# Decay scan caps and chunk ends moved to GpSimd, second-half masks gated on the next pair's keys

### What is the reference?

```python
# q, k, v, f_logit: (4, 8, 768, 48)
def _attn_ref(q, k, v, f_logit):
    f = 1.0 / (1.0 + np.exp(-f_logit))
    state = np.zeros((B, H, D, D), dtype=np.float32)
    for t in range(S):
        state = f[:, :, t, :, None] * state + np.einsum('bhd,bhe->bhde', k[:, :, t], v[:, :, t])
        y[:, :, t] = np.einsum('bhd,bhde->bhe', q[:, :, t], state)
    return y

def reference(...):
    x = attention(...)              # as (4, 768, 384)
    x = _moe_ref(x, ...)            # theta = x @ w_theta; mixing of x*cos, x*sin over tokens; channel net
    return _moe2_ref(x, ...)        # gated network with a spatial product
```

### Which lines change?

The six-column copy into the caps moves from VectorE to GpSimd. The chunk ends, which ScalarE made as exp(-sum) of the chunks' last sums, are now copied by GpSimd out of `w_dn`, which holds the same values. GpSimd's masks of one pair now also wait for the scaled keys of the next pair. The waits that protect the buffers move along. The order of functions on GpSimd is new.

```diff
@@ -282,7 +282,7 @@
 
         @block.gpsimd
         def _(pool):
-            for c in (a_sb, top_done):
+            for c in (a_sb, top_done, starts_done, ends_done):
                 c.open(pool)
             mixer["pool"](pool)
             for i in range(2):
@@ -305,6 +305,27 @@
             pool.memset(half_pi[:, :], HALF_PI).then_inc(const_ready, 1)
             pool.memset(eps[:, :], EPS).then_inc(const_ready, 1)
 
+            def chunk_starts(p, b):
+                i = b % 2
+                pool.wait_ge(ln_done.h, ln_done.at(p, 1))
+                if first(p):
+                    pool.wait_ge(cap_set, 2)
+                pool.wait_ge(cs_done.h, cs_done.at(p.back(2), 1))
+                pool.sem_inc(waits_passed, 1)
+                pool.tensor_copy(view(cap[i], 0, [[CHUNK, NCHUNK]]), view(csum[i], 0, [[CHUNK, NCHUNK]]))\
+                    .then_inc(starts_done.h, 1)
+
+            def chunk_ends(p, b):
+
+                i = b % 2
+                if first(p):
+                    pool.wait_ge(rest_cleared, ENDS_CLEARED)
+                pool.wait_ge(w_done.h, w_done.at(p, 1))
+                pool.wait_ge(st_sb.h, st_sb.at(p.back(2), 1))
+                pool.sem_inc(waits_passed, 1)
+                pool.tensor_copy(view(ends[i], 0, [[NCHUNK, HDIM], [1, NCHUNK - 1]]),
+                                 view(w_dn[i], CHUNK - 1, [[0, HDIM], [CHUNK, NCHUNK - 1]])).then_inc(ends_done.h, 1)
+
             def sum_tops(p, b):
                 pool.wait_ge(cs_done.h, cs_done.at(p, 1))
                 pool.sem_inc(waits_passed, 1)
@@ -312,6 +333,8 @@
                     .then_inc(top_done.h, 1)
 
             def mask_scores(p, b):
+                if not last_pair(p):
+                    pool.wait_ge(k_done.h, k_done.at(p.back(-1), 1))
                 for hd in range(2):
                     pool.wait_ge(a_out.h, a_out.at(p, hd + 1))
 
@@ -320,12 +343,12 @@
                     pool.affine_select(out=group, in_=group, compare_op=ALU.is_ge, fill=0.0, base=0,
                                        pattern=[[0, 3], [1, CHUNK]], channel_multiplier=-1).then_inc(a_sb.h, 1)
 
-            pipeline(pool, [(sum_tops, 2), (mask_scores, 3)])
+            pipeline(pool, [(chunk_ends, 3), (chunk_starts, 1), (sum_tops, 2), (mask_scores, 3)])
 
         @block.scalar
         def _(act):
             m = mixer["scalar"](act)
-            for c in (a_out, lg_done, ln_done, w_done, ends_done, kt_sb, y_sbd):
+            for c in (a_out, lg_done, ln_done, w_done, kt_sb, y_sbd):
                 c.open(act)
             m["open"]()
 
@@ -336,7 +359,6 @@
                 act.wait_ge(f_kept.h, f_kept.at(p, 1))
 
                 act.wait_ge(w_done.h, w_done.at(p.back(2), 2))
-                act.wait_ge(ends_done.h, ends_done.at(p.back(2), 1))
                 act.wait_ge(top_done.h, top_done.at(p.back(2), 1))
                 act.activation(csum[i][:, :], f_raw[i][:, :], ACT.Exp, scale=-1.0).then_inc(lg_done.h, 1)
                 act.wait_ge(lg_done.h, lg_done.at(p, 1))
@@ -347,16 +369,8 @@
                 act.wait_ge(cs_done.h, cs_done.at(p, 1))
 
                 act.wait_ge(q_done.h, q_done.at(p.back(2), 1))
+                act.wait_ge(ends_done.h, ends_done.at(p.back(2), 1))
                 act.activation(w_dn[i][:, :], csum[i][:, :], ACT.Exp, scale=-1.0).then_inc(w_done.h, 1)
-
-            def chunk_ends(p, b):
-
-                if first(p):
-                    act.wait_ge(rest_cleared, ENDS_CLEARED)
-                act.wait_ge(st_sb.h, st_sb.at(p.back(2), 1))
-                act.activation(view(ends[b % 2], 0, [[NCHUNK, HDIM], [1, NCHUNK - 1]]),
-                               view(csum[b % 2], CHUNK - 1, [[0, HDIM], [CHUNK, NCHUNK - 1]]), ACT.Exp, scale=-1.0)\
-                   .then_inc(ends_done.h, 1)
 
             def growths(p, b):
                 i = b % 2
@@ -403,7 +417,7 @@
                     act.wait_ge(const_ready, 7)
                     m["first_z"]()
 
-            pipeline(act, [(neg_logs, 1), (keys_out, 3), (theta_hi, 2), (decays, 2), (growths, 2), (scores_copy, 3), (chunk_ends, 2),
+            pipeline(act, [(neg_logs, 1), (keys_out, 3), (theta_hi, 2), (decays, 2), (growths, 2), (scores_copy, 3),
                            (first_turns, 3), (first_z, 4), (y_out(0), 4), (y_out(1), 4), (first_x, 2)])
 
         @block.tensor
@@ -515,7 +529,7 @@
         @block.vector
         def _(dve):
             m = mixer["vector"](dve)
-            for c in (f_kept, starts_done, cs_done, q_done, k_done, a_masked, st_sb):
+            for c in (f_kept, cs_done, q_done, k_done, a_masked, st_sb):
                 c.open(dve)
             for i in range(2):
                 dve.memset(k_raw[i][:, :], 0.0).then_inc(cleared["k"], 1)
@@ -541,9 +555,6 @@
                 dve.wait_ge(ln_done.h, ln_done.at(p, 1))
                 if first(p):
                     dve.wait_ge(cap_set, 2)
-                dve.wait_ge(cs_done.h, cs_done.at(p.back(2), 1))
-                dve.tensor_copy(view(cap[i], 0, [[CHUNK, NCHUNK]]), view(csum[i], 0, [[CHUNK, NCHUNK]]))\
-                   .then_inc(starts_done.h, 1)
                 dve.wait_ge(starts_done.h, starts_done.at(p, 1))
                 dve.tensor_tensor_scan(csum[i][:, :], csum[i][:, :], cap[i][:, :], 0.0, ALU.add, ALU.min)\
                    .then_inc(cs_done.h, 1)
```

### What did one profiled run look like?

The page is one execution under the profiler, slowest core; times in us unless marked ns, Lnnn a source line. Parts: engine busy times, 40 slices in busy tenths (PEclk is TensorE's granted clock), DMA queues, the critical chain, the costliest instruction groups (busy, mean ns, idle before and its releaser), DMA issues.

```text
span 601.0 us, 11881 instructions
## 1 busy us (share of the span) xinstructions
PE 574.9 (96%) x4226; PEld 554.1 (92%) x4226; DVE 366.5 (61%) x614; ACT 290.1 (48%) x509; POOL 35.9 (6%) x66
## 2 busy tenths in 40 slices
PE   0898999999999999999999999999999999999997
PEld 0787888899999999999999999999999999999996
DVE  6899999777695557446754686556055705570250
ACT  5699999666553334424443536125222522262111
POOL 3223333100000000000000000000000000000000
PEclk9999999999999999999999999999999999999999
DMA  8988989477011230112023550200120010001102
GB/s 169 206 237 255 254 254 301 127 248 253 13 40 41 67 97 35 63 58 75 13 106 104 238 172 2 79 1 1 65 93 1 0 52 26 1 1 40 39 1 81
DMA packets 31113, 58.74 MB, mean 98 GB/s; under 512 B 3680, under 2 KB 23136, under 8 KB 30688
## 3 DMA queue, kind: packets, MB, share of 16 engines
q1 hardware_dynamic: 31072, 58.21, 31.7%
HBM read 44.04 MB, written 14.16 MB: 97 GB/s over the span
## 4 chain that ended last, share of the span: by engine, by line
PE 74%; DVE 3%; issue 2%; ACT 1%; DVEq 0%; ACTq 0%
PE gate_ps L1074 17%; PE theta_bank L1074 11%; PE ringc L1074 11%; PE small_ps L1074 10%; PE mix_ps L1540 8%; PE mix_ps L1545 8%; PE mix_ps L1541 8%; PE small_ps L1504 1%; PE mix_ps L1074 1%; DVE stats L2072 1%; DVE w_lo L79 0%; ACT v L1930 0%; DVE x L1738 0%; DVE vn L2090 0%; ACT w_hi L74 0%
## 5 line engine op out<-in xcount | busy, mean ns | idle before, releaser
L1540 PE MATMUL mix_ps<-w_hi,z_hi 128*128 128x384 f32 x288 | 98.7, 343 | 0.0
L1541 PE MATMUL mix_ps<-w_lo,z_hi 128*128 128x384 f32 x288 | 96.7, 336 | 0.0
L1545 PE MATMUL mix_ps<-w_hi,z_lo 128*128 128x384 f32 x288 | 73.6, 337 | 0.0
L1074 PE MATMUL gate_ps<-w_hi,w_lo 128*128 128x384 f32 x192 | 64.3, 335 | 0.0
L1074 PE MATMUL gate_ps<-w_hi 128*128 128x384 f32 x192 | 64.3, 335 | 0.0
L1074 PE MATMUL gate_ps<-w_lo,w_hi 128*128 128x384 f32 x192 | 64.2, 335 | 0.0
L74 ACT ACTIVATE g_hi<-gate 128x384 fp32r<-128x384 f32 x32 | 16.8, 526 | 81.6 <-DVE gate L2122 81.6
L2118 DVE TENSOR_TENSOR gate<-gate_ps,b_all 128x384 f32<-128x384 f32 x32 | 17.8, 557 | 62.5 <-PE gate_ps L1074 62.5
L1540 PEld LDWEIGHTS mix_ps<-w_hi,z_hi 128*128 128x128 f32 x288 | 54.2, 188 | 0.1
L1541 PEld LDWEIGHTS mix_ps<-w_lo,z_hi 128*128 128x128 f32 x288 | 54.3, 188 | 0.0
L1545 PEld LDWEIGHTS mix_ps<-w_hi,z_lo 128*128 128x128 f32 x288 | 51.9, 188 | 0.3 <-DVE z_lo L79 0.3
(11 more groups left out here) (161 smaller groups left out, 1402.2 us busy)
## 6 DMA issues: line engine op xcount, KB each, us to landing
f_raw<-in_fT_dram SPq DMA_DIRECT2D x32, 144.0 KB, 3.6
k_raw<-in_kT_dram SPq DMA_DIRECT2D x32, 144.0 KB, 3.2
q_raw<-in_qT_dram SPq DMA_DIRECT2D x32, 144.0 KB, 3.8
v_raw<-in_vC_dram SPq DMA_DIRECT2D x16, 288.0 KB, 4.3
xT<-y_sb SPq DMA_DIRECT2D x32, 144.0 KB, 3.5
xt<-xT SPq DMA_DIRECT2D x8, 576.0 KB, 4.1
w_raw<-in_wB_dram SPq DMA_DIRECT2D x6, 768.0 KB, 5.9
u<-xT SPq DMA_DIRECT2D x8, 576.0 KB, 5.0
```

What stands on the lines that cost most here:

```text
L1074: done = pe.matmul(out, a, b, start=(first and n == 0), stop=(last and n == len(terms) - 1))
L1540: pe.matmul(out, z, w_hi[:, weights_of[r]], start=(s == 0 and r == 0), stop=False)
L1541: pe.matmul(out, z, w_lo[:, weights_of[r]], start=False, stop=False)
L1545: last = pe.matmul(out, part(z_lo[i], r * DMODEL + d * 128, 128), w_hi[:, weights_of[r]], start=False, stop=(s == ST - 1 and r == 1))
```

### How long did it take before?

| | |
|---|---|
| time, median of 3 runs | 602.51 us (601.45 to 603.58) |
| the profiled execution's own time | 602.97 us |
| its span | 601.0 us |
| PE busy in the span | 574.9 us (96%) |
| DVE busy | 366.5 us (61%) |
| ACT busy | 290.1 us (48%) |
| POOL busy | 35.9 us (6%), 66 instructions |

### What was expected?

The prediction took VectorE to bound the attention stage, with ScalarE and TensorE close behind. 15 pairs at 0.28 us give 4.2 us, so 602.5 - 4.2 = 598.3 us, range 596.5 to 601.6.

### Faster or slower?

About level: a run takes 0.44% less time than it did.

| | before | after |
|---|---|---|
| time, median | 602.58 us (600.85 to 604.03, 22 runs) | 599.77 us (597.14 to 602.26, 22 runs) |
| ratio to before | | 0.9956, 95% interval 0.9945 to 0.9967 |
| span of the profiled execution | 601.0 us | 598.7 us |

The change makes the kernel 0.44% faster, 0.33 to 0.55%: 2.65 us by the ratio.

The account below looks back on a forecast made before the run.

Parts of the forecast that it names:

- VectorE sets the pace: Attention stage: VectorE never idles in a pair of 5.79 us and would need 5.46 us after the change.
- TensorE stands close behind: Attention stage: TensorE needs about 5.4 us a pair, so 0.28 us a pair is counted rather than 0.33.
- the copy's slot: VectorE, ahead of the decay scan: copy into the caps starts at 75.86, scan at 76.19; removing it saves 0.33 us.
- ScalarE close behind: Attention stage: without the chunk ends, 0.63 us a pair, ScalarE needs at most about 5.2 us a pair.
- The masks, started behind the keys: GpSimd: masks start at 81.1 instead of 80.10, end near 82.9, roughly 1 us before TensorE needs them.
- The way to the other side: GpSimd's masks stretch state and decay scans by 0.4 us or more a pair, or come late: about 605 us; slower 0.06.
- 15 pairs at 0.28 us give 4.2 us: Whole attention stage, pipeline's fill and drain left out: the pairs' gain of 4.2 us passes whole to the end.

### Why was the prediction right in direction and pace, and too high in size?

The prediction was 598.3 us, 4.2 us less than before; measured were 599.77 us and, by the ratio of 0.9956, 2.65 us less. The main cause of the gain is the six-column copy into the caps, which left VectorE. With only that moved and the rest of the kernel as before, it took 0.9965 of the time before (0.9948 to 0.9983), where the whole change took 0.9956 (0.9945 to 0.9967).

**VectorE sets the pace, and a pair gets about 0.3 us shorter.** Right. The scan followed the scan in 5.79 us before and does so in 5.49 us after. The forecast was that VectorE needs 5.46 us, and that 0.28 of the 0.33 us comes through because TensorE stands close behind; it is 0.30. TensorE was busy for 19.62 us of 20 (18.90 before), VectorE for 19.88.

**What the copy's slot was made of.** The prediction took 0.33 us, from the copy's start to the scan's, as the price of the copy. About half of it was a wait: the copy took 0.30 us with GpSimd's second mask still running, and 0.14 us, in a slot of 0.18, in the one later pair in which the masks had ended 0.2 us ahead of it. A copy taken away does not take such a wait along. With the caps alone moved, the decay scan met the same mask and took 1.88 us instead of the 1.73 that it takes in that kernel with no mask in its way: the 0.15 us of the wait came back, and the pace was 5.58 us; it was 5.43 in a step without the mask. The gate takes this wait off VectorE: it starts the masks behind the keys, so that the second one is ready 0.08 us after the decay scan has begun, and it is the mask that waits. Against the 0.15 us gained stand 0.05 us of a new meeting, that of the moved cap copy with VectorE's clamp of the decay logits (0.60 us instead of 0.55), which leaves 5.58 - 0.15 + 0.05 = 5.48; measured is 5.49. So the copy's full slot was to be had only with the gate, and the prediction's sum names neither this nor the new meeting: that its pace came out within 0.03 us was in part luck. The times don't resolve the gate's 0.1 us a pair (the change without the gate: 0.9964, 0.9950 to 0.9979).

**ScalarE close behind, at most 5.2 us a pair once the chunk ends are gone.** It did not set the pace, as forecast. With the chunk ends put back on ScalarE it repeated in 5.56 us and the kernel took 0.9961 (0.9947 to 0.9976): moving the chunk ends shows in no time here.

**The masks, started behind the keys, take 1.8 us and end 1 us before TensorE needs them.** The length failed, with no cost. They took 2.44 us, since the second one waits out the whole decay scan. In one pair they run from 80.24 to 82.68, and the second half of the attended products follows about 0.7 us after the first one's start at 82.27 (half of the 1.35 us to the products behind them at 83.62), near 82.9. By this estimate less than 0.3 us is left, not 1.

**The way to the other side: masks that stretch the scans by 0.4 us or more, for about 605 us.** The mechanism is real, and was kept away from VectorE only by the order of arrival. With the gate and with the caps still on VectorE, the decay scan came behind the second mask and took 2.02 us instead of 1.76: pace 5.96 us and a ratio of 1.0019 (1.0004 to 1.0033) for the gate alone, 5.91 us and 1.0032 (1.0020 to 1.0044) with the chunk ends on GpSimd as well. Without the moved caps the other two parts together make the kernel slower by 0.32%.

**The step that failed: "15 pairs at 0.28 us give 4.2 us".** The gain of a pair was right and the number of steps that bring it was not: from the first decay scan to the last the kernel after gained 0.20 + 2.07 = 2.27 us, and not 4.2. VectorE alone rules fewer than 15 steps, and in some of these there were waits that the kernel before did not have.

- The first four steps are not VectorE's alone. It waits there for TensorE, which runs at little more than half its later rate (2.93 us for score products that later take 1.61). At scan 5, the fifth of the 16 decay scans (one a pair), the kernel after stood 0.42 us behind the one before, 0.20 of it already at the first scan.
- Between scans 5 and 15 a gain of 10 x 0.30 = 3.0 us was to be had, and 2.17 came. The step with the wait for a load of decay logits lost 0.89 us (6.38 - 5.49), three steps of 5.55 to 5.62 us lost 0.32 together, and 0.39 us came on top because one step before had been slow (6.18 us) and did not recur: 3.0 - 0.89 - 0.32 + 0.39 = 2.18.
- The last step gave 0.32, and from the last scan to the mixing products 0.21 us was lost. The kernel after was 1.86 us ahead there and 2.3 us at the end of the span: the last 0.4 us came in the stages behind, which the change doesn't touch, and no run tells why.

The slow step before was the keys' wait for a mask that came ahead of them, in the timeline of the kernel before:

```profile
56.56 1.88 POOL L320 TENSOR_SCALAR_AFFINE_SELECT att<-att 128x384 f32<-128x384 f32 x2 [1.72 <-ACT att L382]
...
56.79 1.27 DVE L574 TENSOR_TENSOR ks<-k_raw,w_up 112x768 f32<-112x768 f32 x1
```

In the kernel after, the gate excludes this. All scalings of the keys, shortest, median and longest in ns, before and after:

```profile
L574 DVE TENSOR_TENSOR ks<-k_raw,w_up x16: 949/953/1273, 13.9 to 102.6; 112x768 f32<-112x768 f32 x16
```

```profile
L585 DVE TENSOR_TENSOR ks<-k_raw,w_up x16: 945/946/959, 14.1 to 100.7; 112x768 f32<-112x768 f32 x16
```

What stays open is the first part. Between scans 3 and 4 the kernel after lost 0.92 us, where TensorE's rate rose later. In eight profiles of seven kernels the attended products of the first pair took 2.80 us five times (both executions of the change, the caps put back, no gate, the caps alone), and 1.97 (before), 2.14 (chunk ends put back) and 1.52 us (the gate alone) once each. No part of the change sorts them. How far this can move one execution is seen with the gate alone: TensorE was at its later rate a pair sooner, scan 5 came 2.46 us ahead of the kernel before, and the execution took 2.0 us less than the median of its kernel. So the pace of the later steps and the medians carry the argument here, and not the difference of two profiled executions. The Trainium skill, page "TensorE: Matmul & The Clock Gate", Part 1, says that the moment at which the clock rises varies from run to run of the same kernel. The two executions of the change agree with each other here (2.80 us in both), so this case doesn't show it. Whether the late rise belongs to the change or to the execution was not settled; between the profiled executions before and after it is worth up to 0.9 us.

The waits for loads of the decay logits are not settled either. In the stretch from 40 to 100 us they occurred in both executions of the change (0.85 and 0.52 us, in different pairs), and in the kernels with the chunk ends put back (0.26 and 0.30) and with the caps alone (0.29, 0.63, 0.22), not in the three with a pace of 5.79 us or more, and not with the gate left out. That a faster pace leaves the loads too little time fits this, and was only argued.

### What carries over to other kernels?

Where VectorE is full and GpSimd has room, even a tiny copy ahead of a long VectorE instruction can be worth moving, as six columns were here, but look first at whether its slot holds a wait: that part stays behind unless the other engine's work is moved too. For each pair of instructions of VectorE and GpSimd that can meet, ask which one arrives first, and place the one that is off the critical path to arrive second. Count the gain only over the steps that the relieved engine really rules, and leave out the first steps, in which it waits for another.

### What did the runs show of the hardware?

GpSimd instructions that read SBUF and VectorE instructions with two SBUF inputs got in each other's way wherever they met in the pairs read here: in nearly every case the second to come was the one that took longer. (With starts within 0.01 us of each other, a mask and the scaling of the keys, it was the mask: 1.34 us instead of 0.52.) The mask of 0.52 us took 1.97 when the decay scan was 0.08 us ahead of it, and ended 0.32 us after it; the decay scan took 2.02 us instead of 1.76 when a mask had begun 0.1 us ahead of it, and 1.88 instead of 1.73 when the mask was further on; the scaling of the keys took 1.27 instead of 0.95. The loss is not the whole of what the first one's record had left: VectorE's scan lost 0.26 us with 0.41 us of the mask to go, and 0.15 us with 0.27 to go. The state scan, with one input in PSUM, and a mask did run together, at 0.74 and 0.52 us. The Trainium skill, page "SBUF — State Buffer", section "Who interferes with whom", describes this: a VectorE instruction with two SBUF inputs contends with a GpSimd instruction that reads SBUF, and the order of issue decides who blocks. The traces agree, with the numbers above.

The clamp of the decay logits on VectorE, an instruction with one SBUF input and a constant, met the small copies of GpSimd in a like way: with the cap copy of 77.57 still running at its start it took 0.60 us instead of 0.55, and in six other pairs the copy of the chunk tops (six columns of the sums) took 0.52 to 0.53 us instead of 0.19 and ended with the clamp. This happens in steps of 5.49 us as well. What the three steps of 5.55 to 5.62 us have of their own is that the clamp starts 0.1 us later, 1.02 to 1.04 us after the start of the masking of the scores on VectorE instead of 0.91 to 0.92; what held it is not shown.
